# Gated MLP by Strassen's scheme: low parts in two passes, weight sums on another engine, ramp tokens respread

### What is the reference?

```python
# q, k, v: (8, 8, 576, 64); p: (8, 8, 32, 64); 4608 tokens, d_model 512
def sm_attn(qq, kk, vv):
    s = scale * np.matmul(qq, kk.transpose(0, 1, 3, 2))
    a = np.exp(s - np.max(s, axis=-1, keepdims=True))
    return np.matmul(a / (np.sum(a, axis=-1, keepdims=True) + 1e-09), vv)
p_packed = sm_attn(p, k, v)
x = sm_attn(q, p_packed, p_packed)            # as 4608 x 512
# gated MLP, d_ff 1536
g, val = x @ w_gate, x @ w_val
x = (g * (1.0 / (1.0 + np.exp(-g))) * val) @ w_out
# ramp MLP, d_ff 2048
h = x @ w_in
g = np.where(h >= 1, h, np.where(h <= -1, 0.0, (h + 1) ** 2 / 4))
out = g @ w_out2
```

### Which lines change?

The low parts of a chunk's tiles are computed in two instructions of 288 columns each instead of one of 576; the fourth difference is mixed one slot earlier; tiles 5 and 6 are cut in the fourth and fifth slot of the next chunk. The four sums of the ramp weights (the first step of prep) go from VectorE to GpSimd, from slot 17 to slot 5 of each round, and the rest of prep is spread over slots 5 to 21. In the last round the ramp tokens are loaded earlier, and their differences and cuts are spread over slots 2 to 20. The first cuts and sums of w_out move from the head into slots 0 and 1 of the first round.

```diff
-        for n in range(3):
-            put("cut_wy", MADE_Y[n])
-        put("mix_wy", 0)
         put("load_q", 1)
...
-            at[6].append(("load_x", 0))
-            for k in range(4):
-                at[10 + k].append(("mix_x", 0, k))
-            for k in range(7):
-                at[14 + k].append(("cut_x_hi", 0, k))
-                at[15 + k].append(("cut_x_lo", 0, k))
+            for k, slot in enumerate((2, 4, 6, 8)):
+                at[slot].append(("mix_x", 0, k))
+            for k, slot in enumerate((9, 10, 12, 14, 17, 18, 20)):
+                at[slot - 1].append(("cut_x_hi", 0, k))
+                at[slot].append(("cut_x_lo", 0, k))
             at[4].append(("load_wo3", 0))
             for c in range(2):
-                at[8 + 2 * c].append(("cut_wo3", 0, c))
-        at[3].append(("load_w2", r))
-        for k, slot in enumerate((17, 18, 18, 19, 20, 21, 22)):
+                at[(13, 22)[c]].append(("cut_wo3", 0, c))
+        if r == B - 2:
+            at[18].append(("load_x", 0))
+        at[1].append(("load_w2", r))
+        for k, slot in enumerate((5, 5, 6, 6, 13, 14, 21)):
             at[slot].append(("prep", r, k))
-        at[23].append(("store_w2", r))
+        at[22].append(("store_w2", r))
         if r == 0:
             at[0][:0] = ("turn2", 0, 2), ("cut_a", 0, 1)
-            at[2].append(("load_wy_raw", 1))
+            at[0] += ("cut_wy", 0), ("cut_wy", 1)
+            at[1] += ("cut_wy", 6), ("mix_wy", 0)
+            at[3].append(("load_wy_raw", 1))
...
-        if e == 4:
-            self.put("cut_y", g, 0)
         if e == 7:
             self.put("mix_y", g, 1)
             self.put("mix_y", g, 2)
-        if g and e == 0:
-            self.put("mix_y", g - 1, 3)
-        if g and e < 3:
-            for c in range(2 * e + 1, 2 * e + 3):
-                self.put("cut_y", g - 1, c)
+            self.put("mix_y", g, 3)
+        for c in ((1, 2), (3, 4), (), (5,), (6,), (), (), ())[e] if g else ():
+            self.put("cut_y", g - 1, c)
+        if e == 4 and g < NY:
+            self.put("cut_y", g, 0)
...
-                    q.wait_ge("yl", i + 1)
+                    q.wait_ge("yl", NJ * (i + 1))
...
-                    e.tensor_tensor(yl[c][:, :, :], y[c][:, :, :], yh[c][:, :, :].bitcast(F32), ALU.subtract
-                                    ).then_inc(sems["yl"], 1)
+                    for k in range(NJ):
+                        e.tensor_tensor(yl[c][:, k, :], y[c][:, k, :], yh[c][:, k, :].bitcast(F32), ALU.subtract
+                                        ).then_inc(sems["yl"], 1)
+                elif name == "prep" and args[1] == 0:
...
```

More of the change, by code:

```diff
@@ L285, in ramp @@
                 self.multiply_y(NY - 1, 1)
+                self.after_hidden(NY * CHUNK + 3)
             self.product(q, "P6")
@@ L297, in ramp @@
             else:
-                self.after_hidden(NY * CHUNK + 2)
+                self.after_hidden(NY * CHUNK + 4)
                 self.multiply_y(NY - 1, 2)
@@ L324, in ramp @@
                 self.multiply_y(NY - 1, 6)
-                self.after_hidden(NY * CHUNK + 3)
+                self.after_hidden(NY * CHUNK + 5)
                 for n in range(1, 3):
@@ L469, in gated_done @@
             q.wait_ge("mixed_y", 4 * NY)
-            q.wait_ge("yl", 7 * NY)
+            q.wait_ge("yl", NJ * 7 * NY)
             q.wait_ge("product_y", multiplied(NY - 1, 6))
@@ L1009, in vector @@
                                     ).then_inc(sems["a_lo"], 1)
[L1010 to L1021, removed]
                 elif name == "mix_x":
@@ L1115, in gpsimd @@
                     q.wait_ge("yh", 7 * g + c + 1)
-                    e.tensor_tensor(yl[c][:, :, :], y[c][:, :, :], yh[c][:, :, :].bitcast(F32), ALU.subtract
-                                    ).then_inc(sems["yl"], 1)
+                    for k in range(NJ):
+                        e.tensor_tensor(yl[c][:, k, :], y[c][:, k, :], yh[c][:, k, :].bitcast(F32), ALU.subtract
+                                        ).then_inc(sems["yl"], 1)
+                elif name == "prep" and args[1] == 0:
+                    i, _ = args
+                    s, raw = wi_mix, wi_raw
+                    q.wait_ge("wi_out", 32 * i)
+                    q.wait_ge("wi_in", 32 * (i + 1))
+                    e.tensor_tensor(s[:, 2], raw[:, 1, 0:2], raw[:, 1, 2:4], ALU.add).then_inc(sems["mixed_w"], 1)
+                    q.wait_ge("mixed_w", 4 * i + 1)
+                    e.tensor_tensor(s[:, 3], s[:, 2], raw[:, 0, 0:2], ALU.subtract).then_inc(sems["mixed_w"], 1)
+                    e.tensor_tensor(s[:, 4], raw[:, 0, 0:2], raw[:, 1, 0:2], ALU.subtract
+                                    ).then_inc(sems["mixed_w"], 1)
+                    q.wait_ge("mixed_w", 4 * i + 2)
+                    e.tensor_tensor(s[:, 5], raw[:, 0, 2:4], s[:, 3], ALU.subtract).then_inc(sems["mixed_w"], 1)
                 elif name == "prep" and args[1] > 2:
```

### What does the profiler show before the change?

One profiled execution on the slowest core, in us unless ns is written; L12 is line 12 of the kernel. 1 busy time (PEld: TensorE's weight loads), 2 busy tenths in 40 slices (PEclk: granted clock), 3 DMA queues, 4 the chain that ended last, 5 costly groups with the idle time before them and its releaser, 6 DMA issues.

```text
span 1549.0 us, 26512 instructions
## 1 busy us (share of the span) xinstructions
PE 1483.6 (96%) x10232; PEld 1328.1 (86%) x10232; DVE 849.8 (55%) x1627; ACT 784.9 (51%) x1610; POOL 752.8 (49%) x801
## 2 busy tenths in 40 slices
PE   5989989999999999999799999999999999999999
PEld 3778878888898888888798888988889888889887
DVE  4687777778677677777843352342343334234222
ACT  4644634345444444534445575465565556556454
POOL 2575664646546564575554443434343443434342
PEclk8999999999999999999999999999999999999999
DMA  9849979696896968768375254435336345424331
GB/s 336 298 164 323 320 246 294 196 329 211 284 288 220 301 202 266 222 225 291 121 265 188 95 169 150 132 111 195 120 100 220 96 143 177 143 96 164 116 119 65
DMA packets 162765, 309.76 MB, mean 200 GB/s; under 512 B 14160, under 2 KB 102224, under 8 KB 162640
## 3 DMA queue, kind: packets, MB, share of 16 engines
q0 software_dynamic: 48240, 163.34, 32.9%
q1 hardware_dynamic: 114400, 144.72, 27.6%
HBM read 263.45 MB, written 44.56 MB: 199 GB/s over the span
## 4 chain that ended last, share of the span: by engine, by line
PE 87%; DVE 7%; ACT 3%; issue 1%; DMA 1%; SPq 0%; DVEq 0%; ACTq 0%
PE bank L548 82%; PE bank L632 2%; DVE g_lo L948 2%; ACT yh L810 1%; ACT g_hi L788 1%; DVE wi_lo_raw L1018 1%; DVE wi_lo_raw L1017 1%; DVE wi_lo_raw L1021 1%; DMA wy_raw<-w_out 1%; PE bank L599 1%; PE bank L582 1%; PE bank L571 1%; ACT yl_raw L805 0%; DVE x L988 0%; PE bank L620 0%
## 5 line engine op out<-in xcount | busy, mean ns | idle before, releaser
L1149 POOL TENSOR_TENSOR g3l<-g3l_raw,g3h 128x384 fp32r<-128x384 f32 x192 | 199.1, 1037 | 431.8 <-ACT g3h L868 431.5
L1047 DVE TENSOR_TENSOR total<-bank,kept 128x384 f32<-128x384 f32 x192 | 107.0, 557 | 469.1 <-PE bank L548 243.4
L548 PE MATMUL bank<-yh,wy 128*128 128x288 f32 x1344 | 307.9, 307 | 35.8 <-DVE x L988 34.4
L1116 POOL TENSOR_TENSOR yl<-yl_raw,yh 128x576 fp32r<-128x576 f32 x168 | 255.3, 1544 | 61.3 <-ACT yh L810 61.2
L548 PEld LDWEIGHTS bank<-yh,wy 128*128 128x128 f32 x1344 | 231.7, 194 | 49.6 <-issue 48.8
L548 PE MATMUL bank<-a_hi,g_hi 128*128 128x288 f32 x768 | 235.6, 307 | 11.8 <-DVE g_lo L948 5.5
L548 PE MATMUL bank<-a_hi,g_lo 128*128 128x288 f32 x768 | 229.2, 298 | 0.0
L548 PE MATMUL bank<-a_lo,g_hi 128*128 128x288 f32 x768 | 229.2, 298 | 0.0
L548 PE MATMUL bank<-wo3h,g3l 128*128 128x512 f32 x576 | 227.8, 396 | 0.0
L548 PE MATMUL bank<-xh,wi_lo 128*128 128x384 f32 x672 | 227.3, 338 | 0.0
L548 PE MATMUL bank<-xh,wi_hi 128*128 128x384 f32 x672 | 227.3, 338 | 0.0
(11 more groups left out here) (99 smaller groups left out, 2619.6 us busy)
## 6 DMA issues: line engine op xcount, KB each, us to landing
wy<-wy_scratch POOLq DMA_DIRECT2D x147, 512.0 KB, 4.8
w_raw<-w_gate SPq DMA_DIRECT2D x48, 512.0 KB, 4.5
w_raw<-w_val SPq DMA_DIRECT2D x48, 512.0 KB, 6.1
wi_hi<-w_scratch POOLq DMA_DIRECT2D x47, 512.0 KB, 4.0
wi_lo<-w_scratch POOLq DMA_DIRECT2D x47, 512.0 KB, 4.7
wi_hi<-w_scratch POOLq DMA_DIRECT2D x47, 384.0 KB, 5.4
wi_lo<-w_scratch POOLq DMA_DIRECT2D x47, 384.0 KB, 5.8
wy_scratch<-wy SPq DMA_DIRECT2D x21, 512.0 KB, 6.6
```

The costliest lines, as they stand in the source:

```text
L548: done = e.matmul(out, a, b, start=first and c == 0, stop=last and c == n - 1, skip_group_check=again)
L1047: e.tensor_tensor(total[t % 2][:, :], sums[k != 1][:, 0:TT], kept[(0, 2, 1, 3)[k]][:, :], ALU.add).then_inc(sems["sum"], 1)
L1116: e.tensor_tensor(yl[c][:, :, :], y[c][:, :, :], yh[c][:, :, :].bitcast(F32), ALU.subtract).then_inc(sems["yl"], 1)
L1149: e.tensor_tensor(gl[t % GR][:, :], ramp_raw[t % GR][:, :], gh[t % GR][:, :].bitcast(F32), ALU.subtract).then_inc(sems["gl"], 1)
```

### How fast was the old version?

| | before |
|---|---|
| median of 3 runs | 1550.35 us |
| profiled execution: its time, its span | 1550.79 us, 1549.0 us |
| busy: TensorE, its weight loads | 1483.6 us (96%), 1328.1 us |
| busy: VectorE | 849.8 us (55%) |
| busy: ScalarE | 784.9 us (51%) |
| busy: GpSimd | 752.8 us (49%) |
| low parts yl on GpSimd (L1116) | x168, 255.3 us busy, 1544 ns each |

### What did the forecast say?

TensorE was taken to bound the kernel where the change acts; 34.4 us of folds, about 2.5 of activation waits and 13 of clock, near 50 at most, less 5, left 45: 1505 us, between 1495 and 1522.

### What happened to the run time?

New time over old: 0.973, so faster.

The changed kernel takes 1508.96 us (median of four runs, 1507.73 to 1510.00) against 1550.39 us (1549.91 to 1552.54) for the one before: a ratio of 0.973, 95% interval 0.9713 to 0.9747, or 41.4 us less. The profiled execution took 1509.34 us, with a span of 1507.6 us.

A forecast was written before the change was run, and what follows sets the result against it.

The forecast's parts named there:

- some 3 us a round: Ramp weights' four sums moved to GpSimd: about 3 us a round there, on an engine busy for half of the span.
- The clock term: TensorE after a fold wait: granted clock 0.50 for some 3.2 us, about 1.6 us lost, 8 times, 13 us in all.
- all 34.4 us of the waits for folds: TensorE's ten waits ended by VectorE folding a product into x: 34.4 us, all counted as won.
- 2.5 of the 3.0 us of waits for the activation product: TensorE's waits for the activation product: about 2.5 of 3.0 us counted as won.
- 5 us for waits that remain or appear: Taken off the gain for shorter waits, mostly in the last round, where VectorE stays crowded: 5 us.
- the head: Steps ahead of the first round, with weights cut later: counted as nothing.
- The feared outcome: GpSimd falls behind each round, ScalarE's and TensorE's queues wait some 7 us a round: about 1560 us; slower 0.02.

### Why was the prediction right, and what it mis-sized?

**The main cause.** Before the change, VectorE had to do four sums of the ramp weights in slot 17 of each round, and the folding of a finished product into x, for which TensorE's next product waits, stood behind them in its queue. These sums read two operands from SBUF, and GpSimd was cutting low parts all that time: in the fourth round they took 5.32 us together, against 1.66 us where GpSimd had no low parts to cut. TensorE waited 3.62 us there and then ran at a granted clock of 0.50 for about 3.2 us. The change takes the sums out of that place, and TensorE's waits for a fold went from 34.4 us to 8.8. Of the 40.7 us that the profiled execution has won by the last slot, 33.9 come from slots 16 to 20 of rounds 2 to 7, where this wait was; the first round gives 4.7 back and the last adds 10.8.

**Which part of the change did it: the slot.** The prediction said that the sums leave VectorE and cost GpSimd only some 3 us a round. They do (2.95 us measured: 0.74 + 0.74 + 0.73 + 0.74), but once the slot is changed the engine adds nothing that rounds 2 to 7 show. With the new slots alone and the sums still on VectorE the kernel took 1514.12 us, and rounds 2 to 7 gained 34.4 us, against 34.6 with the whole change. With the move to GpSimd alone, in the old slot, it took 1524.04 us: the fold came in time, but ScalarE waited 2.49 us for the sums there, and TensorE lost 1.7 us once in each of rounds 2 to 7 to a wait that followed.

**Why the sums were slow.** The wait follows the length of the four sums: 5.32 us of sums and 3.62 us of wait before; 3.87 and 2.16 with the low parts only split in two passes; 3.40 and 1.69 with the split and the new slots for the low parts. Each step of the wait is the step of the sums to within 0.01 us. In the kernel before, GpSimd's passes followed each other every 1.57 us (6.28 us for four) and a sum took 1.54 to 1.64 us; with halved passes they followed every 0.97 us (3.88 for four) and a sum took 0.92 to 1.03 us. One sum got through per pass. The fold itself reads one operand from PSUM, and its 192 instructions took 418 to 459 ns whatever GpSimd did. The Trainium skill, "SBUF — State Buffer", section "SBUF: two separate sides", says that a VectorE instruction with two SBUF inputs and a GpSimd instruction that reads SBUF contend for a shared port pair, which is an exclusive lock: the one that starts first has it for the whole instruction, and the other fully blocks. The paces just given agree with a lock held for one instruction; one sum in the first round lasted past four GpSimd instructions (last section), which is more than that rule alone says.

**Why the parts do not add up.** The sums' move alone won 26.6 us, the slots alone 36.5 and the low parts alone 21.8, 84.9 together, where the whole won 41.4. They shorten the same wait. With the sums out of the way the low parts' change was worth little: with it undone in the changed kernel the time was 1510.61 us.

**The clock term.** The prediction counted 1.6 us of slow clock behind each of eight waits. In slots 16 to 20 of the fourth round the changed kernel won 5.36 us, of which 3.62 is the wait; that leaves 1.7 for the clock, so there this was right. Over rounds 2 to 7 it won 34.6 us and the six waits had been 21.7; that leaves about 13, or 2.2 a round. In the third, fifth and seventh round the slow clock lasted longer, some 5 us, as the third round's row in the kernel before shows (us; busy us and count of PE, PEld, DVE, ACT, POOL; granted clock; DMA share; GB/s):

```profile
291.58:296.60 5.02, 5.02 (x21) 5.02 (x22) 2.53 (x6) 0.26 (x1) 3.58 (x4) 0.50 0.39 116
```

The length of a wait alone does not tell whether the clock falls behind it. With the low parts only split in two passes, waits of 2.16 us were followed by the lower clock in four rounds of six; with the new slots for the ramp weights alone, a wait of 3.08 us in the first round was followed by 6 us at 1.00. The row behind that wait:

```profile
95.17:101.17 6.00, 6.00 (x54) 5.19 (x54) 5.62 (x12) 3.28 (x8) 2.22 (x2) 1.00 0.75 223
```

What decides it is not shown.

**What was mis-sized.** The prediction added up 50 us at most (all 34.4 us of the waits for folds, 2.5 of the 3.0 us of waits for the activation product, 13 us of clock). It took off 5 us for waits that remain or appear, "mostly in the last round", and counted as nothing that weights of w_out are cut later, in the first round instead of the steps ahead of it (the head). The total was nearly right and the place was wrong. The waits for the activation product fell to 0.5 us, as counted; of the 8.8 us of fold waits that are left, 7.5 stand in the first round. In slots 16 to 20, where the wait behind the ramp weights' sums was, all eight rounds together won 49.8 us: 6.8 in the first, 33.9 in the next six, 9.0 in the last. The last round won 10.8 us in all, with 2.4 us of TensorE's waits left after 640 us. The first round lost 11.6 us in its other slots, which is what the 5 us should have covered. That the total came so near is in part luck: the clock cost more a round than was counted, and the first round lost more.

In the first round VectorE has other sums, those of w_out: one took 4.99 us instead of 0.69 and TensorE waited 4.40 us behind it, others took 1.75 to 1.79 us with waits of 2.9 and 3.08 us. It is the very mechanism that the prediction saw at the ramp weights. The wait of 3.08 us comes with the new slots for the ramp weights, which put low parts of these on GpSimd beside the sums: it is there in each of the four kernels with these slots, and 0.9 us in the four without. A wait of 2.4 to 4.4 us at the end of the round is there in all seven kernels but not in the one before, where the four sums took 0.68 to 0.69 us each while GpSimd stood idle; moving only the engine of the ramp weights' sums was enough to bring it (3.87 us). How much the steps moved out of the head cost stays open: with them back the profiled execution started slot 8 of the first round 2.0 us earlier, but the median was 1508.66 us over runs from 1503.56 to 1513.05. The spreading of the ramp tokens was never run alone, so its share of the last round's 10.8 us is not shown; with the ramp weights' slots alone that round won 6.6.

**The feared outcome did not come.** The prediction saw about 1560 us if GpSimd fell behind in each round. It did not: from 130 to 660 us TensorE has only short waits for a low part that VectorE cuts (g_lo), 5.7 us in six, where the kernel before had 4.6.

### What carries over to other kernels?

Before a wait is put down to an engine that is too busy, look at which instructions stand ahead of the releasing one in its queue, and whether they are longer there than elsewhere: here four small sums took 5.32 us in one slot and 1.66 us in another. A side task that only has to be done once a round belongs in a slot where nothing urgent stands behind it and where the engine that it conflicts with is quiet; that gave most of the gain without a change of engine. When several parts of a change each help alone, undo them one by one in the changed kernel before crediting them.

### What did the runs show of the hardware?

A VectorE instruction with both operands in SBUF does not always get through after one GpSimd instruction: in the first round a 128x512 one, 0.69 us otherwise, lasted 4.99 us, from 115.82 to 120.81 us, past four GpSimd instructions in a row. It ended only after the last of them, at 120.26 us. Most sums got through one per GpSimd instruction, and why this one did not is not shown.

A TensorE wait of 2.16 us was followed by matmuls at the lower clock level (1.2 GHz, a spacing of 0.24 us instead of 0.13) from 383.83 to 387.17 us; waits of the same length at the same place of two other rounds of that kernel were followed by a granted clock of 1.00, and so was one of 3.08 us in another kernel. Between these lengths some waits were followed by the lower clock and some were not.
